# Expert 0's weights loaded in chunks 1 and 2, and the last gated group in two halves of 256 tokens

### What is the reference?

```python
# q, k, v: (4, 8, 768, 40); gates (4, 8, 768)
for t in range(S):
    m_new = np.maximum(f_gate[:, :, t] + m, i_gate[:, :, t])
    f_stab, i_stab = np.exp(f_gate[:, :, t] + m - m_new), np.exp(i_gate[:, :, t] - m_new)
    m = m_new
    C = f_stab * C + i_stab * np.einsum('bhd,bhe->bhde', vt, kt)
    n = f_stab * n + i_stab * kt
    y[:, :, t] = o * np.einsum('bhde,bhe->bhd', C, qt) / np.maximum(np.abs(nq), 1.0)
# experts: x (3072, 320), w1 (8, 320, 1024), w2 (8, 1024, 320)
for e in range(E):
    h = np.maximum(x[mask] @ w1[e], 0.0)
    out[mask] = gate_w[mask, None] * eom[mask, e, None] * (h @ w2[e])
# gated feed-forward: w_gate, w_val (320, 1536), w_out (1536, 320)
gate = 1.0 / (1.0 + np.exp(-(x @ w_gate)))
return (gate * (x @ w_val)) @ w_out
```

### What was edited?

Expert 0's raw weights are issued by SyncE while it loads chunk 1, and their high parts by GpSimd in chunk 2. In the last tile the last group is computed in two halves of 256 tokens, each with its own semaphores and parts of PSUM banks; the outputs of the group before and of the halves are issued between them.

```diff
--- before.py
+++ after.py
@@ -328,7 +328,7 @@
 
         @block.sync
         def _(sp):
-            def load_chunk(c, raws=False):
+            def load_chunk(c):
                 for b in range(B):
 
                     sp.wait_ge(scores_done, (c * B + b) * NG + NG)
@@ -336,8 +336,6 @@
                     load_src(sp, keep, c, b)
                     sp.wait_ge(inter_done, c * B + (b + 1))
                     load_qk(sp, keep, kq_d, c, b)
-                    if raws and b < 3:
-                        load_raw(sp, keep, w1_d, w2_d, 0, 0, keep.raw_first, (b,))
 
             sp.dma_start(ig[:], ig_d).then_inc(gates_in, 16)
             sp.dma_start(fg[:], fg_d).then_inc(gates_in, 16)
@@ -369,10 +367,12 @@
                     sp.wait_ge(rows_ready, 4)
                 load_cum(sp, keep, 1, b)
                 load_src(sp, keep, 1, b)
+                if b < 3:
+                    load_raw(sp, keep, w1_d, w2_d, 0, 0, keep.raw_first, (b,))
             sp.wait_ge(rows_ready, 6)
             with sp.Fori(2, NC - 2) as c:
                 load_chunk(c)
-            load_chunk(NC - 2, raws=True)
+            load_chunk(NC - 2)
             load_chunk(NC - 1)
             pads(sp, range(0, E, 2))
             sp.wait_ge(padded, 16 * E)
@@ -521,9 +521,9 @@
             chunk(0)
             pool.wait_ge(tab_copied, 2)
             chunk(1)
-            with pool.Fori(2, NC - 2) as c:
+            chunk(2, highs=True)
+            with pool.Fori(3, NC - 1) as c:
                 chunk(c)
-            chunk(NC - 2, highs=True)
             chunk(NC - 1)
 
             for b in range(B):
@@ -1184,6 +1184,11 @@
         ghl_done = m.sem("ghl_done")
         o_done = m.sem("o_done")
         o_last = m.sem("o_last")
+        half_gate, half_val, half_sig, half_gt, half_ghh, half_ghl = (
+            m.sem(f"half_{name}") for name in ("gate", "val", "sig", "gt", "ghh", "ghl"))
+        HALF = TW // 2
+        half_g = [bank[2][:, 0:HALF], bank[1][:, HALF:TW]]
+        half_v = [bank[3][:, 0:HALF], bank[0][:, HALF:TW]]
         o_copied = [m.sem(f"o_copied{i}") for i in range(2)]
         stored = [m.sem(f"stored{b}") for b in range(B)]
         ticks = m.sem("eticks")
@@ -1401,6 +1406,12 @@
                     if isinstance(T, int) and T == 0 and f % GW == 0 and f + GW < GB:
                         high_parts(f // GW + 1)
                         out_high(f // GW + 1)
+                    if last and f == GB - 1:
+                        act.wait_ge(gt_done, n + 1)
+                        act.wait_ge(o_done, n + 1)
+                        for i in range(2):
+                            half(i)
+                        break
                     act.wait_ge(gate_done, n + 1)
                     act.wait_ge(gt_done, n + 1)
                     nc.scalar.activation(sg[f % 2][:], p_g[f % 2][:], ACT.Sigmoid).then_inc(sig_done, 1)
@@ -1411,6 +1422,14 @@
                         gx_high(T + 1, X_AT.index(f), (T + 1) & 1)
                     if f == 0 and not (isinstance(T, int) and T == 0):
                         results(T - 1)
+
+            def half(i):
+
+                cols = slice(i * HALF, (i + 1) * HALF)
+                act.wait_ge(half_gate, i + 1)
+                nc.scalar.activation(sg[1][:, cols], half_g[i], ACT.Sigmoid).then_inc(half_sig, 1)
+                act.wait_ge(half_gt, i + 1)
+                nc.scalar.copy(ghh[1][:, cols], gt[1][:, cols]).then_inc(half_ghh, 1)
 
             x_high(0)
             for t in range(4):
@@ -1564,6 +1583,11 @@
                     if isinstance(T, int) and T == 0 and f % GW == 0 and f + GW < GB:
                         low_of_group(f // GW + 1)
                         out_low_of(f // GW + 1)
+                    if last and f == GB - 1:
+                        dve.wait_ge(ghh_done, n + 1)
+                        for i in range(2):
+                            half(i)
+                        break
                     dve.wait_ge(sig_done, n + 3)
                     dve.wait_ge(val_done, n + 1)
                     dve.wait_ge(ghh_done, n + 1)
@@ -1574,6 +1598,15 @@
                         gx_low(T + 1, X_AT.index(f), (T + 1) & 1)
                     if f == 0 and not (isinstance(T, int) and T == 0):
                         results(T - 1)
+
+            def half(i):
+
+                cols = slice(i * HALF, (i + 1) * HALF)
+                dve.wait_ge(half_sig, i + 1)
+                dve.wait_ge(half_val, i + 1)
+                nc.vector.tensor_tensor(gt[1][:, cols], half_v[i], sg[1][:, cols], ALU.mult).then_inc(half_gt, 1)
+                dve.wait_ge(half_ghh, i + 1)
+                nc.vector.tensor_tensor(ghl[1][:, cols], gt[1][:, cols], ghh[1][:, cols].bitcast(F32), ALU.subtract).then_inc(half_ghl, 1)
 
             row_places()
             x_low(0)
@@ -1665,20 +1698,27 @@
                     last = nc.tensor.transpose(x_bank(T, k)[:, b * P:(b + 1) * P], yg[b][:, k * P:(k + 1) * P], identf[:])
                 last.then_inc(gxt_done, 1)
 
-            def hidden(to, T, par, f, a):
+            def hidden(to, T, par, f, a, toks=slice(0, TW)):
 
                 cols = slice(a * F2 + f * P, a * F2 + (f + 1) * P)
                 high = [gh[:, k, cols] for k in range(KB)]
                 low = [gl[f // GW][:, k, a, f % GW * P:(f % GW + 1) * P] for k in range(KF)]
-                x_h = [gxh[:, bass.ds(par, 1), k, :].rearrange("p u t -> p (u t)") for k in range(KB)]
-                x_l = [gxl[:, bass.ds(par, 1), k, :].rearrange("p u t -> p (u t)") for k in range(KB)]
+                x_h = [gxh[:, bass.ds(par, 1), k, toks].rearrange("p u t -> p (u t)") for k in range(KB)]
+                x_l = [gxl[:, bass.ds(par, 1), k, toks].rearrange("p u t -> p (u t)") for k in range(KB)]
                 pairs = [(high[k], x_h[k]) for k in range(KF)] + [(low[k], x_h[k]) for k in range(KF)]
                 pairs += [(high[k], x_l[k]) for k in range(KF)] + [(high[KF], x_h[KF]), (high[KF], x_l[KF])]
                 for i, (w, x) in enumerate(pairs):
-                    last = nc.tensor.matmul(to[:], w, x, start=(i == 0), stop=(i == len(pairs) - 1))
+                    last = nc.tensor.matmul(to, w, x, start=(i == 0), stop=(i == len(pairs) - 1))
                 return last
 
-            def outputs(T, f, final=False):
+            def output(f, b):
+
+                tok = slice(b * P, (b + 1) * P)
+                nc.tensor.matmul(p_o[b], ghh[f % 2][:, tok], oh[:, f, :], start=(f == 0), stop=False)
+                nc.tensor.matmul(p_o[b], ghh[f % 2][:, tok], ol[:, f, :], start=False, stop=False)
+                return nc.tensor.matmul(p_o[b], ghl[f % 2][:, tok], oh[:, f, :], start=False, stop=(f == GB - 1))
+
+            def outputs(T, f):
                 n = T * GB + f
                 if isinstance(T, int) and T == 0 and f % GW == 0:
                     pe.wait_ge(out_low, f // GW + 1)
@@ -1688,14 +1728,38 @@
                     pe.wait_ge(o_copied[0], T * 2 + 2)
                     pe.wait_ge(o_copied[1], T * 2 + 2)
                 for b in range(B):
-                    tok = slice(b * P, (b + 1) * P)
-                    nc.tensor.matmul(p_o[b], ghh[f % 2][:, tok], oh[:, f, :], start=(f == 0), stop=False)
-                    nc.tensor.matmul(p_o[b], ghh[f % 2][:, tok], ol[:, f, :], start=False, stop=False)
-                    last = nc.tensor.matmul(p_o[b], ghl[f % 2][:, tok], oh[:, f, :], start=False, stop=(f == GB - 1))
-                    if final:
-                        last.then_inc(o_last, 1)
-                if not final:
-                    last.then_inc(o_done, 1)
+                    last = output(f, b)
+                last.then_inc(o_done, 1)
+
+            def last_halves(T):
+
+                f, n, par = GB - 1, T * GB + GB - 1, T & 1
+
+                def half(i):
+
+                    toks = slice(i * HALF, (i + 1) * HALF)
+                    pe.wait_ge(sig_done, n + (i + 1))
+                    hidden(half_g[i], T, par, f, 0, toks).then_inc(half_gate, 1)
+                    pe.wait_ge(gt_done, n + 2)
+                    hidden(half_v[i], T, par, f, 1, toks).then_inc(half_val, 1)
+
+                def finish(i):
+
+                    pe.wait_ge(half_ghh, i + 1)
+                    pe.wait_ge(half_ghl, i + 1)
+                    for b in (2 * i, 2 * i + 1):
+                        output(f, b).then_inc(o_last, 1)
+
+                half(0)
+                pe.wait_ge(ghh_done, n + 2)
+                pe.wait_ge(ghl_done, n)
+                for b in range(2):
+                    output(f - 1, b)
+                half(1)
+                finish(0)
+                for b in range(2, B):
+                    output(f - 1, b)
+                finish(1)
 
             def tile(T, last=False):
                 par = T & 1
@@ -1705,10 +1769,13 @@
                     n = T * GB + f
                     if isinstance(T, int) and T == 0 and f % GW == 0:
                         pe.wait_ge(low_done, (KF + 1) * (f // GW + 1))
```

(8 more changed lines are left out.)

### What did one profiled run look like?

The page is one execution under the profiler, slowest core; times in us unless marked ns, Lnnn a source line. Parts: engine busy times, 40 slices in busy tenths (PEclk is TensorE's granted clock), DMA queues, the critical chain, the costliest instruction groups (busy, mean ns, idle before and its releaser), DMA issues.

```text
span 882.4 us, 16558 instructions
## 1 busy us (share of the span) xinstructions
PE 851.2 (96%) x5033; PEld 758.0 (86%) x5034; DVE 394.1 (45%) x795; ACT 276.4 (31%) x585; POOL 311.6 (35%) x304
## 2 busy tenths in 40 slices
PE   7999999977999999999998999999999999999996
PEld 6888888876899989999997888888888888888885
DVE  8788889877232232322335552232232232232222
ACT  5234444431333233232334342222222222222221
POOL 8425435532889888875011001101101101100101
PEclk9999999979999999999999999999999999999998
DMA  8545588528566666286211010010010010000000
GB/s 290 163 120 160 160 250 249 151 77 254 169 185 195 187 187 187 75 274 123 66 43 54 1 36 1 30 35 1 30 34 2 30 34 3 30 0 0 30 1 30
DMA packets 39167, 87.08 MB, mean 99 GB/s; under 512 B 6504, under 2 KB 24280, under 8 KB 38488
## 3 DMA queue, kind: packets, MB, share of 16 engines
q1 hardware_dynamic: 23816, 38.83, 15.3%
q0 software_dynamic: 11344, 40.30, 15.0%
q10 hardware_dynamic: 3968, 7.47, 2.8%
HBM read 69.84 MB, written 16.34 MB: 98 GB/s over the span
## 4 chain that ended last, share of the span: by engine, by line
PE 74%; DVE 1%; issue 1%; POOL 0%; ACT 0%; DMA 0%; POOLq 0%; SPq 0%; ACTq 0%; DVEq 0%
PE bank L1678 29%; PE bank L1620 11%; PE bank L1694 5%; PE bank L1692 5%; PE bank L1693 5%; PE bank L1637 4%; PE bank L1639 4%; PE bank L1638 4%; PE bank L1629 3%; PE bank L1621 2%; PE bank L1609 1%; PE bank L1665 1%; POOL out L1258 0%; PE bank L1720 0%; DVE wt L146 0%
## 5 line engine op out<-in xcount | busy, mean ns | idle before, releaser
L1678 PE MATMUL bank<-wt 128*128 (+1 forms) x1152 | 274.9, 391 | 1.8 <-DVE eh L1570 1.1
L1678 PEld LDWEIGHTS bank<-wt 128*128 128x128 f32 x1152 | 213.3, 188 | 43.5 <-DVE eh L1570 1.5
L1570 DVE TENSOR_TENSOR eh<-bank,sg 128x512 f32<-128x512 f32 x72 | 49.8, 692 | 214.8 <-PE bank L1678 193.1
L1252 POOL TENSOR_TENSOR yg<-yg,order 128x384 f32<-128x384 f32 x24 | 20.3, 870 | 216.6 <-DMA yg<-ys_sorted 216.5
L1620 PE MATMUL bank<-wt,exh 128*128 (+1 forms) x310 | 93.6, 400 | 1.5 <-DVE exl L1511 1.4
L135 POOL TENSOR_TENSOR wt<-raw,wt 128x2048 f32 (+2 forms) x21 | 89.0, 4239 | 5.0 <-POOL wt L127 3.7
L1692 PE MATMUL bank<-wt,ehh 128*128 128x320 f32 x288 | 90.1, 313 | 0.6 <-DVE ehl L1572 0.6
L1409 ACT CAST ehh<-eh 128x512 fp32r<-128x512 f32 x72 | 44.6, 620 | 142.9 <-DVE eh L1570 142.9
L1694 PE MATMUL bank<-wt,ehl 128*128 128x320 f32 x288 | 89.1, 309 | 0.0
L1693 PE MATMUL bank<-wt,ehh 128*128 128x320 f32 x288 | 88.9, 309 | 0.0
L1527 DVE TENSOR_TENSOR ehl<-bank,ehh 128x512 fp32r<-128x512 f32 x62 | 40.0, 686 | 109.4 <-ACT ehh L1372 105.8
(11 more groups left out here) (260 smaller groups left out, 1418.7 us busy)
## 6 DMA issues: line engine op xcount, KB each, us to landing
raw<-in_w POOLq DMA_DIRECT2D x7, 1280.0 KB, 12.2
kq<-in_kq SPq DMA_DIRECT2D x24, 360.0 KB
raw<-in_w POOLq DMA_DIRECT2D x7, 1024.0 KB, 7.1
kv<-in_kv ACTq DMA_DIRECT2D x20, 320.0 KB, 3.4
yg<-ys_sorted SPq DMA_DIRECT2D x24, 192.0 KB, 2.9
wt<-in_w POOLq DMA_DIRECT2D x16, 256.0 KB, 4.0
xin<-xs_sorted SPq DMA_DIRECT2D x21, 192.0 KB, 3.3
ys_sorted<-ey SPq DMA_DIRECT2D x21, 192.0 KB, 1.9
```

Source lines behind the costliest of these rows:

```text
L1570: nc.vector.tensor_tensor(gt[f % 2], p_v[:], sg[f % 2][:], ALU.mult).then_inc(gt_done, 1)
L1678: last = nc.tensor.matmul(to[:], w, x, start=(i == 0), stop=(i == len(pairs) - 1))
```

### How fast was the old version?

| | |
|---|---|
| median of 3 runs | 884.66 us (884.63 to 884.75) |
| profiled execution | 884.0 us, span 882.4 us |
| TensorE (PE) busy | 851.2 us, 96% |
| VectorE (DVE) busy | 394.1 us, 45% |
| GpSimd (POOL) busy | 311.6 us, 35% |
| ScalarE (ACT) busy | 276.4 us, 31% |
| PE on the chain that ended last | 74% |

### What was predicted before the run?

The prediction took the kernel to be bound by TensorE, busy in 96% of the span. From 884.66 us it took 0.9 for the tail and 0.2 for the loads, giving 883.5 us, 8 in 10 between 882.3 and 884.6.

### Did it help?

About level: a run takes 0.23% less time than it did.

The kernel after took 882.66 us (median of 14 executions, 881.85 to 883.78), the kernel before in the same sitting 885.12 us (14 executions, 882.70 to 886.83). The ratio is 0.9977 with a 95% interval of 0.9969 to 0.9986, that is about 2.0 us less (1.2 to 2.7). Here and in the experiments the ratio, with its interval, is an estimate of its own and not the quotient of the two medians. The profiled execution of the kernel after took 883.78 us and has a span of 881.2 us.

What follows compares the result with a forecast made beforehand.

Steps and rivals of the forecast that it cites:

- the case that was given 24%: Whole kernel: the change makes it faster by over 0.2%, chance 0.24.
- the term for the loads: Attention: moving the 5 MB of loads to a calmer stretch gives back some time, counted as 0.2 us.
- the line through 320 and 512 columns: Last tile: matmul pitches of about 0.145 and 0.22 us, extended to about 0.12 us at 256 columns.
- its terms 1.95 + 0.88 + 1.95: Last group from 867.52: 16 half matmuls, 6 outputs of the group before, 16 half matmuls; second value ends near 872.4.
- the step from there to the first copy: Tail on ScalarE: second half's product (about 0.42 us) and cast (about 0.37 us), then the copy near 873.4 to 873.5.
- the bound and the reason: Attention, stretch with DMA share 0.93: relieving it of the moved loads gives back at most some 0.6 us.

### Why the forecast of 883.5 us held in the tail and missed the reason in the loads

**The outcome and its main cause.** The change saved about 2.0 us (ratio 0.9977, 0.9969 to 0.9986). The main cause, and the largest part that is shown, is the earlier start of the tail: from the last group's first matmul to the first store it went from 8.07 to 7.00 us, 1.07 us less, and with the halves alone and the loads left where they were it was 7.00 us again. The second part is in the attention: 154.14 us before, 153.42 us after, and 153.40 us with the loads alone. Together 1.8 us. The two traces' spans differ by less, 1.2 us, because the kernel after reaches the first of the copies between which the attention is measured 0.35 us later and needs 0.27 us more between the attention and its last group, where the granted clock fell at other places.

**The time and the chances.** The forecast was 883.5 us (882.3 to 884.6; its sum 884.66 - 0.9 - 0.2 is 883.56), about 1.2 us less, and 69% for a difference within 0.2%. The kernel before took 885.12 us in the sitting of the result, 884.66 us when the forecast was made. The measured 882.66 us lies in the range and the direction was right; the size was too small, and at 0.23% the ratio lies just beyond the bound of 0.2%, in the case that was given 24%. That the time came near is in part luck, as the term for the loads was right in sign and for a reason that the runs refute.

**The tail: the mechanism was right, the size a little small.** The forecast was that four serial stores set the end, that the first copy starts them, and that this copy stands behind the second half's cast on ScalarE; it expected 0.9 us. The measured gain is 1.07 us. A matmul of 256 columns takes 0.12 us start to start ((2.02 - 0.19) / 15), as the line through 320 and 512 columns gave. The matmuls of the second half end at 872.31, 4.89 us after the first of the group, where about 4.9 us was expected (872.4; its terms 1.95 + 0.88 + 1.95 add up to 4.78, or 872.3). The term that was mis-sized is the step from there to the first copy: 1.0 to 1.1 us expected, 0.87 us measured (872.31 to 873.18), because the product starts 0.10 us later, the cast 0.46 us after the product and the copy 0.31 us after the cast, before the cast's recorded 0.41 us are over. That the first copy sets the end was shown by taking it out from behind the cast: the first store then came 0.40 us earlier (6.60 us) though TensorE finished 0.23 us later. The stores kept their gaps of 0.30 us, as forecast.

**The loads: the step that failed.** The forecast took the DMA engines' load in one stretch (122.5 to 150.5 us, a share of 0.93, TensorE idle for 1.5 us) for what the moved loads could relieve, at most some 0.6 us, part of which the new place could take back, and counted 0.2 us. Measured were 0.72 us: 1.15 us gained from the 15th of the attention's 24 units on, and 0.44 us lost in the seven units before, where GpSimd now issues its loads. That the new place takes some back was foreseen; the bound and the reason were not right. Moving the raw weights alone, about half of the bytes, took the share in that stretch from 0.93 to 0.78 and left the attention as it was (154.12 us). Moving only the point within the unit (one batch of one chunk) at which GpSimd issues the other half, with all bytes in the old chunk, took 0.40 us off (153.74 us). So the place of GpSimd's instructions against VectorE's changes the attention by itself; that the bytes of that other half add nothing isn't shown, as no run moved them without their issue. In the kernel before, two GpSimd operations behind an issue of 0.61 us (at 139.96) fall on a small VectorE operation, which takes 1.27 us instead of 0.16 us, and TensorE then waits 0.37 us for a result of VectorE behind it. Without an issue in that unit the same operation took 0.41 us, TensorE did not wait, and the unit took 6.30 us instead of 6.93 us. The Trainium skill says, in "SBUF — State Buffer", section "Who interferes with whom", that a VectorE instruction with two SBUF inputs contends with a GpSimd instruction that reads SBUF. It says there too that the order of issue decides which of the two is held up. The traces agree with the first: three operations with both inputs in SBUF stretch (the sum of the state at line 751, the product at line 760 and the small maximum at line 764), and over all 24 units of the kernel before two operations with one input in PSUM keep their length (lines 733 and 748, 0.48 to 0.50 and 0.53 to 0.55 us). Two inputs in SBUF are not the only case, though: line 759, on 8 elements per partition with a single input, in SBUF, stretches as well, from 0.18 us at the median to 1.43 us at most (at 132.92, beside GpSimd). The order can't be read from the recorded starts: line 764 starts at 140.47, 0.09 us ahead of GpSimd's copy, and is the one that takes 1.27 us.

**The gain of the loads is no fixed number.** It was 0.72 us with the whole change and 0.74 us with both loads moved, 0.10 us with the high parts alone, and 0.01 us in another profile with the attention of the kernel after (the one with the copy moved ahead of the cast). Nearly all of that difference lies in one unit, which takes 6.65 or 7.33 us: in the first case a VectorE operation there takes 0.55 us, in the second 1.17 us. In the three traces with the high parts in their old place and order the attention took 154.09 to 154.14 us. How often the kernel after takes either way stays open: each kernel has one trace.

**What stays open.** Single executions of one kernel differ by up to 4.7 us (882.25 to 886.96 us in 35 of the kernel before), and their span goes with the mean granted clock: 883.7 to 885.4 us in the 16 at 0.988, 881.1 and 881.4 us in the two at 0.993. The kernel after had a mean clock of 0.9911 over its 14 executions, that of before 0.9898 over those 35, in another sitting. An equal mean clock doesn't settle the size: at 0.990 the median span is 880.95 us after (6 executions) and 883.0 us before (7), 2.05 us less, but at 0.993 it is 881.0 us after (4) and 881.25 us before (2), 0.25 us less. None of the 14 executions of the kernel after had 0.988, where 16 of those 35 had it, so part of the 2.0 us may be the clock. The timed runs of the parts (ratios 0.9984 for the halves, 0.9987 for the loads) fit gains of 1.07 and 0.72 us, but their intervals of 0.0022 and 0.0028 are too wide to confirm the shares; those rest on the traces. Open is also why the first unit of the attention ends later in the four traces with the raw weights moved (34.70 to 34.89 against 34.54 to 34.65 us), which in the two traces of before and after takes back half of the loads' 0.72 us. Whether the change also makes a low clock rarer where the experts begin and end wasn't tested.

### What carries over to other kernels?

At the end of a kernel, find what starts the last serial chain (here the first copy ahead of four stores 1.27 us apart) and bring that forward; an engine that serves in order may hold a finished result back behind work that nobody waits for as urgently. Ahead of moving a load because the DMA engines are busy, look at the issuing engine: an issue of 0.6 us on GpSimd shifts its operations, and a small VectorE operation that reads SBUF may then take many times its length (1.27 instead of 0.16 us here). For effects below 1 us measure between two points of the trace on either side of the changed stretch, since a whole execution also holds the luck of the clock.

### What did the runs show of the hardware that was not expected?

- A VectorE operation on 8 elements per partition took 0.16 us with GpSimd idle, and 1.27 us beside it, through two GpSimd operations in a row (0.46 and 0.72 us).
- The same two operations went either way from one trace to another: with GpSimd's start recorded 0.28 us behind VectorE's in two traces, VectorE's operation took 0.55 us in one and 1.17 us in the other (0.55 us at 0.29 and 1.17 us at 0.27 us in two more).
- A VectorE operation on 8 elements per partition with one input, in SBUF, took from 0.17 to 1.43 us in the attention of the kernel before, while two with an input in PSUM stayed within 0.03 us.
- The attention is otherwise repeated to 0.05 us between executions and kernels (154.14, 154.09 and 154.12 us), while the stretch from its end to the first store, whole last group, took from 685.86 to 688.87 us in five traces, by where TensorE's granted clock stood at its lower level after the pauses at 185 to 208 us and 470 to 476 us.
